# Second layer: rows beyond whole groups of 128 move from the first half's pass to the last pass

**Profiler page.** One profiled execution on the slowest core, in us unless ns is written; L12 is line 12 of the kernel. 1 busy time (PEld: TensorE's weight loads), 2 busy tenths in 40 slices (PEclk: granted clock), 3 DMA queues, 4 the chain that ended last, 5 costly groups with the idle time before them and its releaser, 6 DMA issues.

```text
span 1122.4 us, 30686 instructions
## 1 busy us (share of the span) xinstructions
PE 1074.4 (96%) x7894; PEld 1004.2 (89%) x7895; DVE 795.8 (71%) x1431; ACT 574.1 (51%) x1232; POOL 483.8 (43%) x529
## 2 busy tenths in 40 slices
PE   3999899999999999999999999999999999999996
PEld 3779799898999899999999999998998899999995
DVE  8996999999588754456666776555777885656663
ACT  2335245455545445446665444445776555555552
POOL 1000255656444355444454444444445544545451
PEclk9997799999999999999999999999999999999999
DMA  8437433333322333345564333325974544543420
GB/s 262 126 97 226 111 100 114 118 96 113 103 80 89 90 107 94 105 154 151 171 184 134 102 81 105 101 77 181 272 226 148 144 127 120 155 130 115 131 68 14
DMA packets 105064, 143.78 MB, mean 128 GB/s; under 512 B 27770, under 2 KB 82365, under 8 KB 104764
## 3 DMA queue, kind: packets, MB, share of 16 engines
q1 hardware_dynamic: 85612, 99.74, 30.4%
q0 software_dynamic: 19408, 43.53, 13.2%
HBM read 111.53 MB, written 34.99 MB: 131 GB/s over the span
## 4 chain that ended last, share of the span: by engine, by line
PE 76%; DVE 9%; issue 5%; DMA 5%; ACT 2%; DVEq 1%; ACTq 0%; SPq 0%; POOL 0%; POOLq 0%
PE ps_y L2012 19%; PE ps_y L2018 10%; PE ps_h L1949 8%; PE ps_h L1953 6%; PE ps_h L1950 6%; PE ps_h L1956 6%; PE ps_h L1937 4%; PE ps_h L1769 3%; PE ps_x L1926 2%; DMA prod<-y_rows 2%; PE ps_y L2039 2%; PE ps_x L1927 2%; DVE h_lo L1112 1%; DMA out_dram<-y,write_now 1%; DMA row<-in_moe_w_dram 1%
## 5 line engine op out<-in xcount | busy, mean ns | idle before, releaser
L2012 PE MATMUL ps_y<-w_hl,h_hi 128*128 128x400 f32 (+1 forms) x1344 | 370.3, 360 | 0.7 <-ACT h_hi L1581 0.7
L1112 DVE SCALAR_TENSOR_TENSOR h_lo<-ps_h,h_hi 128x512 fp32r<-128x512 f32 x404 | 258.7, 686 | 137.0 <-ACT h_hi L1581 131.9
L604 POOL DMA_INDIRECT row<-x_rows,read_now x200 | 229.2, 1146 | 281.5 <-issue 234.4
L1581 ACT ACTIVATE h_hi<-ps_h 128x512 fp32r<-128x512 f32 x370 | 202.8, 595 | 206.7 <-PE ps_h L1937 134.5
L2018 PE MATMUL ps_y<-w_hl,h_lo 128*128 128x200 f32 (+1 forms) x1344 | 294.0, 259 | 1.6 <-DVE h_lo L1112 1.5
L2012 PEld LDWEIGHTS ps_y<-w_hl,h_hi 128*128 128x128 f32 x1344 | 244.6, 188 | 0.9 <-ACT h_hi L1581 0.9
L2018 PEld LDWEIGHTS ps_y<-w_hl,h_lo 128*128 128x128 f32 x1344 | 235.6, 191 | 3.6 <-DVE h_lo L1112 3.5
L1949 PE MATMUL ps_h<-xa_hi,w1a_hi 128*128 128x256 f32 x672 | 202.9, 302 | 3.9 <-issue 1.7
L1953 PE MATMUL ps_h<-xa_lo,w1a_hi 128*128 128x256 f32 x672 | 190.6, 284 | 0.6 <-DVE xa_lo L1091 0.6
L1950 PE MATMUL ps_h<-xa_hi,w1a_lo 128*128 128x256 f32 x672 | 189.0, 281 | 0.0
L1956 PE MATMUL ps_h<-xb_hh,w1b_hl 128*128 128x256 f32 x672 | 188.1, 280 | 0.0
(11 more groups left out here) (247 smaller groups left out, 1648.7 us busy)
## 6 DMA issues: line engine op xcount, KB each, us to landing
w_raw<-in_moe_w_dram SPq DMA_DIRECT2D x32, 768.0 KB, 5.1
w1a_raw<-in_moe_w_dram SPq DMA_DIRECT2D x32, 512.0 KB, 3.5
w1b_raw<-in_moe_w_dram SPq DMA_DIRECT2D x64, 256.0 KB
x_rows<-tok SPq DMA_DIRECT2D x14, 512.0 KB, 3.3
x_rows<-tok SPq DMA_DIRECT2D x28, 256.0 KB
x_pad<-in_x_dram SPq DMA_DIRECT2D x2, 2688.0 KB, 10.5
row<-x_rows,read_now POOLq DMA_INDIRECT x200
x_pad<-y_rows SPq DMA_DIRECT2D x14, 200.0 KB
```

The source lines that it names most:

```text
L604: pool.indirect_dma_start(out=row[:, buffer, u, 0:XW if p < C else SCALED_W], out_offset=None, in_=x_rows[p], in_offset=bass.IndirectOffse ...
L1112: nc.vector.scalar_tensor_tensor(out=h_lo[:, i * GF:(i + 1) * GF, :], in0=ps_h[:, i, :].rearrange("p (f t) -> p f t", f=GF), scalar=0.0, i ...
L1581: act.activation(h_hi[:, i * GF:(i + 1) * GF, :], ps_h[:, i, :].rearrange("p (f t) -> p f t", f=GF), ACT.Relu).then_inc(h_hi_ready, 1)
L2012: nc.tensor.matmul(first, h_hi[:, i, cols], both_w, start=(i == 0), stop=False)
```

**Starting point.**

| | us |
|---|---|
| median of 3 runs (lowest, highest) | 1127.87 (1124.14, 1128.3) |
| span of the profiled execution | 1122.4 |
| TensorE matmul busy | 1074.4 (96%) |
| VectorE (DVE) busy | 795.8 (71%) |
| ScalarE (ACT) busy | 574.1 (51%) |
| GpSimd (POOL) busy | 483.8 (43%) |
| one gather of 128 rows on GpSimd's queue, L604, mean | 1.146 |
| one ScalarE step of h_hi, L1581, mean | 0.595 |

**Computes.**

```python
# 1: a causal filter of 7 taps per head, on x (2, 3584, 192)  ->  x (7168, 192)
# 2: mixture of 8 experts, the two best of each token
# 3: mixture of 8 experts, the best of each token alone:
def _moe2_ref(x, w_gate, w1, w2):
    N, D = x.shape                      # 7168, 192
    E = w_gate.shape[1]                 # 8; w1 is (8, 192, 1024), w2 (8, 1024, 192)
    logits = x @ w_gate
    expert_idx = np.argmax(logits, axis=1)
    probs = np.exp(logits - logits.max(-1, keepdims=True))
    probs /= probs.sum(-1, keepdims=True) + 1e-09
    gate_w = probs[np.arange(N), expert_idx]
    out = np.zeros((N, D), dtype=np.float32)
    for e in range(E):
        mask = expert_idx == e
        if not mask.any():
            continue
        h = np.maximum(x[mask] @ w1[e], 0.0)
        out[mask] = gate_w[mask, None] * (h @ w2[e])
    return out
```

**Patch.** Pass 2 rounds each expert's number of groups of 128 down instead of up (at least one group). The tokens that find no place there get a position far outside of all tiles (FAR), and pass 3 gives them places behind its own tokens of the same expert. For that, pass 3 marks two sets of tokens, its own and the carried ones, and its gathers read from one tensor that holds both halves. MARK of the last side work comes one step earlier and the marks are made in two steps.

```diff
--- before.py
+++ after.py
@@ -36,6 +36,7 @@
     XW = 2 * P
     SCALED_W = XW + 1
     NOWHERE = 4 * N
+    FAR = float(4 * P * P)
     BLOCK_T = 4
     NB = TP // BLOCK_T
     BLOCK = BLOCK_T * D
@@ -58,7 +59,9 @@
             return ctx.enter_context(nc.semaphore(name))
 
 
-        x_rows = [nc.dram_tensor(f"x_rows{p}", (S, XW if p < C else SCALED_W), F32, kind="Internal").ap() for p in range(PASSES)]
+        x_rows = [nc.dram_tensor(f"x_rows{p}", (S, XW), F32, kind="Internal").ap() for p in range(C)]
+        scaled_rows = nc.dram_tensor("scaled_rows", (N, SCALED_W), F32, kind="Internal").ap()
+        x_rows += [scaled_rows[c * S:(c + 1) * S, :] for c in range(C)]
         first_rows = nc.dram_tensor("first_rows", (SUB, P), F32, kind="Internal").ap()
         y_rows = nc.dram_tensor("y_rows", (2 * N, DE), F32, kind="Internal").ap()
 
@@ -85,7 +88,6 @@
         TOKEN_HALVES = (slice(0, TP * H // 2), slice(TP * H // 2, TP * H))
         taps = [sb(f"taps{c}", [P, TP * H, K]) for c in range(C)]
         noise_sb = sb("noise_sb", [P, TP * E])
-        AHEAD = 4
         stage_a = taps[0][:, :, :].rearrange("p a k -> p (a k)")[:, 0:2 * P].rearrange("p (t d) -> p t d", d=P)
         stage_b = taps[0][:, :, :].rearrange("p a k -> p (a k)")[:, 2 * P:2 * D].rearrange("p (t d) -> p t d", d=DR)
         turned_b_in = taps[0][:, :, :].rearrange("p a k -> p (a k)")[:, 2 * D:2 * D + P]
@@ -101,6 +103,9 @@
         share_exp = [noise_sb[:, :].rearrange("p (t e) -> p t e", e=E), lane[2]]
         narrow = [sb(f"narrow{i}", [P, TP]) for i in range(3)]
         count_sb = sb("count_sb", [P, 2, E])
+        place_base = sb("place_base", [P, E])
+        room = sb("room", [P, E])
+        carried = sb("carried", [P, E])
         tiles_f = sb("tiles_f", [P, E])
         tiles_end = sb("tiles_end", [P, E])
         tiles_before = sb("tiles_before", [P, 1])
@@ -154,6 +159,8 @@
         GATES_EARLY, TURNED_EARLY = 3, 5
         w2_more = sb("w2_more", [P, FC * P])
         w2_gates = sb("w2_gates", [P, E + 1, FC, E])
+        kept_hot = w2_more[:, 0:TP * E].rearrange("p (t e) -> p t e", e=E)
+        kept_rank, beyond = (w2_more[:, TP * (E + i):TP * (E + i + 1)] for i in range(2))
         early_place = (w2_more[:, :], row[:, 1, :, :].rearrange("p u w -> p (u w)")[:, 0:FC * DR])
         w2_staged = [*[early_place] * 4, *((x_pad[:, at:at + FC * P], x_pad[:, at + FC * P:at + FC * D])
                                            for at in range(PAD * D, PAD * D + 3 * FC * D, FC * D)), early_place]
@@ -283,29 +290,30 @@
 
 
 
-        COLS = (2, 2, AHEAD)
+        COLS = (2, 2, 4)
         FIRST = (0, 3, 2)
         LAST = tuple(FIRST[p] + TP // COLS[p] - 1 for p in range(PASSES - 1))
         SCORE = (LAST[0] + 2, LAST[1] + 1, LAST[2] + 1)
         COUNT = (SCORE[0] + 4, SCORE[1] + 1, SCORE[2] + 1)
-        MARK = (COUNT[0] + 2, COUNT[1] + 3, COUNT[2] + 3)
+        MARK = (COUNT[0] + 2, COUNT[1] + 3, COUNT[2] + 2)
         BATCH = 8
         FIRST_MARKS = 16
-        MARK_STEPS = (2, 1, 1)
+        GROUPS_MARKED = (2, 2, 1, 2)
+        MARK_STEPS = GROUPS_MARKED[1:]
         LIST = (MARK[0] + MARK_STEPS[0], MARK[1] + 2, MARK[2] + 2)
         STEPS = LIST[2] + 1
         SHARE_PARTS = 4
         assert all(LIST[p] - COUNT[p] >= SHARE_PARTS for p in (1, 2)) and TP % SHARE_PARTS == 0
-        LEAST = tuple(choices_of * S // T for choices_of in (2, 2, 1))
-        assert max(LIST[:2]) + 2 < 2 * S // T and TP % AHEAD == 0
+        LEAST = (2 * S // T, 2 * S // T, (S - E * (P - 1) + T - 1) // T)
+        assert max(LIST[:2]) + 2 < 2 * S // T and LAST[2] < LEAST[2] and TP % COLS[2] == 0
 
         def hots_before(p):
 
-            return sum(TP * choices(q) for q in range(p))
+            return sum(TP * GROUPS_MARKED[q] for q in range(p))
 
         def marks_before(p):
 
-            return 2 * TP // BATCH + sum(2 * choices(q) for q in range(1, p))
+            return 2 * TP // BATCH + sum(2 * GROUPS_MARKED[q] for q in range(1, p))
 
         def first_column(p, j, lag):
 
@@ -326,8 +334,7 @@
         def tile_bounds(eng, p, e):
 
             _, row_of = nc.values_load_multi_w_load_instructions(
-                table[p][0:1, bass.ds(e * 4, 4)], engines=[eng.engine], min_val=0, max_val=PASSES * MAXT,
-                skip_runtime_bounds_check_because="place() bounds them")
+                table[p][0:1, bass.ds(e * 4, 4)], engines=[eng.engine], min_val=0, max_val=PASSES * MAXT)
             return bounded(row_of)
 
         def bounded(row_of):
@@ -602,7 +609,7 @@
 
                 for u in range(SUB):
                     pool.indirect_dma_start(
-                        out=row[:, buffer, u, 0:XW if p < C else SCALED_W], out_offset=None, in_=x_rows[p],
+                        out=row[:, buffer, u, 0:XW if p < C else SCALED_W], out_offset=None, in_=x_rows[p] if p <= C else scaled_rows,
                         in_offset=bass.IndirectOffsetOnAxis(ap=rows_of[:, u:u + 1], axis=0)).then_inc(rows_loaded[buffer], 16)
 
             def gather_next(p):
@@ -874,13 +881,19 @@
 
             def count_tiles(p, step, v):
 
-                def parts(dst, src, n):
-
-                    step(v.tensor_scalar(dst, src, (n - 1) / 2, 1.0 / n, ALU.add, ALU.mult))
+                def parts(dst, src, n, up=1):
+
+                    step(v.tensor_scalar(dst, src, up * (n - 1) / 2, 1.0 / n, ALU.add, ALU.mult))
                     step(v.tensor_scalar(dst, dst, ROUNDER, None, ALU.add))
                     step(v.tensor_scalar(dst, dst, -ROUNDER, 1.0, ALU.add, ALU.max))
 
-                parts(halves[:, :], count_sb[:, 1, :], P)
+                if p == C + 1:
+                    step(v.tensor_tensor(count_sb[:, 1, :], count_sb[:, 1, :], carried[:, :], ALU.add))
+                parts(halves[:, :], count_sb[:, 1, :], P, -1 if p == C else 1)
+                if p == C:
+                    step(v.tensor_scalar(room[:, :], halves[:, :], float(P), None, ALU.mult))
+                    step(v.tensor_tensor(carried[:, :], count_sb[:, 1, :], room[:, :], ALU.subtract))
+                    step(v.tensor_scalar(carried[:, :], carried[:, :], 0.0, None, ALU.max))
                 parts(tiles_f[:, :], halves[:, :], SUB)
                 step(v.tensor_scalar(expert_base[:, :], tiles_f[:, :], float(SUB), None, ALU.mult))
                 step(v.tensor_tensor(halves[:, :], expert_base[:, :], halves[:, :], ALU.subtract))
@@ -888,18 +901,43 @@
 
             def give_places(p, step, v):
 
-                ks = slice(0, choices(p))
-                step(v.tensor_tensor(expert_base[:, :], tiles_end[:, :], tiles_f[:, :], ALU.subtract))
-                step(v.tensor_scalar(expert_base[:, :], expert_base[:, :], float(T), -1.0, ALU.mult, ALU.add))
-                step(v.tensor_tensor(expert_base[:, :], expert_base[:, :], count_sb[:, 0, :], ALU.add))
-                step(v.tensor_tensor(rank[:, :, :], rank[:, :, :], expert_base[:, :].unsqueeze(1).broadcast_to(wide), ALU.add))
-                for k, hot in enumerate((hot1, hot2)[ks]):
-                    step(v.tensor_tensor(d_lane[:, :, :], hot[:, :, :], rank[:, :, :], ALU.mult))
-                    step(v.tensor_reduce(pos[:, k, :], d_lane[:, :, :], AX, ALU.add))
+                def chosen_of(dst, hot, values):
+
+                    step(v.tensor_tensor(d_lane[:, :, :], hot[:, :, :], values, ALU.mult))
+                    step(v.tensor_reduce(dst, d_lane[:, :, :], AX, ALU.add))
+
+                def of_experts(buf):
+                    return buf[:, :].unsqueeze(1).broadcast_to(wide)
+
+                def out_of_tiles(dst, src, op):
+
+                    step(v.tensor_scalar(beyond[:, :], src, 0.0, FAR, op, ALU.mult))
+                    step(v.tensor_tensor(dst, dst, beyond[:, :], ALU.add))
+
+                step(v.tensor_tensor(place_base[:, :], tiles_end[:, :], tiles_f[:, :], ALU.subtract))
+                step(v.tensor_scalar(place_base[:, :], place_base[:, :], float(T), None, ALU.mult))
+                step(v.scalar_tensor_tensor(out=expert_base[:, :], in0=place_base[:, :], scalar=-1.0, in1=count_sb[:, 0, :],
+                                            op0=ALU.add, op1=ALU.add))
+                if p == C + 1:
+                    step(v.tensor_tensor(expert_base[:, :], expert_base[:, :], carried[:, :], ALU.add))
+                step(v.tensor_tensor(rank[:, :, :], rank[:, :, :], of_experts(expert_base), ALU.add))
+                chosen_of(pos[:, 0, :], hot1, rank[:, :, :])
+                if p < C:
+                    chosen_of(pos[:, 1, :], hot2, rank[:, :, :])
+                elif p == C:
+                    step(v.tensor_copy(kept_hot[:, :, :], hot1[:, :, :]))
+                    step(v.tensor_tensor(room[:, :], room[:, :], place_base[:, :], ALU.add))
+                    chosen_of(kept_rank[:, :], hot1, of_experts(room))
+                    step(v.tensor_tensor(kept_rank[:, :], pos[:, 0, :], kept_rank[:, :], ALU.subtract))
+                    out_of_tiles(pos[:, 0, :], kept_rank[:, :], ALU.is_ge)
```

(21 more changed lines are left out.)

**Estimate beforehand.** TensorE was taken to bound the kernel, so time follows number and kind of tiles. From 1128 us, 29 us of tiles less and 17 us of costs more gave 1116; predicted 1115 us, range 1102 to 1127.

**Outcome.** The edit cost 1.8% of the run time.

The kernel after takes 1144.34 us (median of 4 runs, 1143.68 to 1149.58) against 1127.15 us before (4 runs). The ratio on record is 1.0179, with a 95% interval of 1.0145 to 1.0213; the quotient of the two medians is 1.015. So it is slower, clear of the noise, by 17 to 20 us, and whether that is more or less than 2% stays open. 1115 us (1102 to 1127) was predicted.

A forecast was written before the change was run, and what follows sets the result against it.

The forecast's parts named there:

- The tile sum: Pass 2 and the last pass: 39 us of tiles go, 10 us return for two experts' extra groups, net 29 us.
- The terms set against the gain: End of pass 2, DVE's added steps and weight loading: 11, 3 and 3 us, together 17 us against the gain.
- The hole behind pass 2: End of pass 2: step 14 falls behind the last tile, TensorE waits for list, gathers, transposes and splits, 11 us.
- The work that DVE gets: Two already full tiles: some 15 more DVE steps, 0.4 us wide and 0.2 us narrow, 3 us.
- Waits for weights of one-tile experts: Pass 2: shorter experts leave less time to load and split weights, 3 us.
- The price of 3 us for a full tile that becomes a half one: Tiles of pass 2: 128 rows out of a full tile (9.9 us, half tile 6.8) give 3.1 us.
- The slow side: One-tile experts wait some 5 us each, clock falls between passes, three or four experts need another group: 1135 us; slower 0.08.

The follow-up runs named there:

- checks_pe: The kernel before with run-time checks of the tile table on TensorE's own loads alone, clamps on the other engines: 1153.94 us against 1124.46, ratio 1.0289.

**Why the prediction was wrong.**

The kernel was forecast to fall from 1128 to 1115 us (the forecast's own sum gives 1116) and took 1144.34 us.

**The tile sum was right.** The prediction said that pass 2 (first half of the second layer) loses four half tiles and turns four full ones into half ones (39 us), and that two experts need one more group in the last pass (10 us back). The changed kernel has 10 full and 4 half tiles in pass 2 where it had 14 and 4, and 16 full ones in pass 3 where it had 15: 29 us of tile work less. TensorE's matmul time fell by less: by 20 us in all, and by 11 over the four passes (957.6 to 946.2). In passes 0 and 1, with the same tiles, it rose by 2.9 and 2.8 us at a granted clock of 0.99 instead of 1.00; in pass 2 the granted clock was 0.91.

**The step that failed first was a cost left out of the sum: the run-time checks.** The diff takes away a `skip_runtime_bounds_check_because`, and the trace after shows 144 assertions on the loaded values on TensorE where the trace before shows none; the prediction put nothing for it. This is the largest single cause of the outcome. The kernel before with these checks alone took 1150.64 us against 1123.39 us, 27 us more; with the checks on TensorE's loads alone it took 1153.94 us against 1124.46, with the checks on all the other engines 1124.87 us. The changed kernel with clamps in their place took 1130.96 us, 13 us less than with the checks (18 us less over its four passes). They cost on the engine with the least slack (in the passes before, TensorE's matmuls took 957.6 of 973.7 us, DVE was busy for 679.1 and ScalarE for 524.2): each value takes a register instruction of 146 ns and an assertion of 18 ns, 144 times in all, and the idle time of TensorE's matmuls for which the profile shows nothing that they waited for (issue), ahead of a tile's first, rose from 1.7 us in 4 places to 16.9 us in 23. Behind the two longest of these, of 2.57 and 2.94 us at the changes to passes 1 and 2, matmuls soon came 0.21 us apart instead of 0.12, at a granted clock of 0.50 (463.4 to 465 us and 777.46 to 779). The two passes that carry nothing became 4.9 and 10.8 us longer.

**The terms set against the gain were too small.** With clamps in place of the checks the changed kernel was still 7 us slower than the one before (1130.96 against 1123.39 us). Up to 4 of these may be the clamps, which alone made a ratio of 1.0017 (0.9989 to 1.0046) and 978.1 against 973.7 us over the four passes; with the same clamps on both sides the changed kernel took 3 us more over its passes. Its gain of 29 us was eaten so:
- The hole behind pass 2 was put at 11 us. Its mechanism was right: 14 tiles against 15 steps of side work, and the list made behind the last tile. The last half tile together with the hole takes 24.3 us instead of 6.8, so it is 17.5 us, some of it the tile's own side work (TensorE was idle for 12.1 us at a stretch). The last store of the gate's shares was 3 us of it (storing them earlier brought the 24.3 to 21.6 us). The first tile behind it then took 12.2 us instead of 9.8, at a granted clock of 0.79, for which the sum had nothing.
- The work that DVE gets was put at 3 us, for some 15 small steps. These cost about 1 us. But the second set of marks, which the prediction never priced, costs 8.4 us: with nothing carried, pass 2 took 184.7 us with two sets and 176.3 us with one. The marks are 5 us more on DVE, in tiles in which it had almost no time left: in the first of them it was busy for 9.3 of 10.1 us without the new steps and for 14.5 of 15.4 with them.
- Waits for weights of one-tile experts were put at 3 us. One of them was 7.6 us in one profile: the second tile of pass 2 took 17.4 us instead of 9.8, with ScalarE idle for 6.9 us ahead of a split whose weights had not come, and its next copy of h behind that split. In other profiles of the changed kernel and its variants that wait was 1.8 and 4.4 us and the tile took 10.0 and 13.9, so 3 us was not far off.

**Half a tile is not worth its matmuls everywhere.** The price of 3 us for a full tile that becomes a half one was read in pass 1, from a tile without side work. With four full tiles made half ones and the number of tiles kept, pass 2 became shorter by 3.5 us and not by 12; those half tiles took 8.6 to 13.9 us. In the longest of them DVE was busy for 13.0 of 13.9 us with side work and splits, and TensorE for 8.6.

Added up for pass 2 with clamps in place of the checks, tile by tile from two profiles: the tiles alone, at 9.8 and 6.8 us, are worth 39 us. Of these 17.5 went into the last tile with its hole, 7.6 into the second tile, 3.5 into the full tile with the marks (13.6 us, where the tile of the same step was 10.1), and 1 into the rest, which leaves the 9.6 us that were measured (165.3 against 174.9 us). The 8.4 us of the second set do not stand beside these as a term of their own: they were measured with nothing carried, and here half of the marks' 10 us on DVE runs in the last tile. Pass 3 gives 11.9 us back: 9.7 for its full tile and 2.4 in its first tile, at the granted clock of 0.79. So the carrying is worth nothing before a single check is counted. The slow side that the prediction described (1135 us, by weights, clock and more groups) had two of the actual causes in it, with a chance of 0.08 for a slower kernel, but not the largest.

**What to carry to other kernels.**

Read every line of a diff for instructions on the engine that bounds the kernel, register code too: here a bounds check was two more instructions for each value, which cost nothing measurable on four other engines (ratio 1.0005) and 29 us on TensorE (1153.94 against 1124.46). Where a value must be kept in range there, clamps did it for next to nothing (ratio 1.0017).

Before tiles are taken out of a pass, ask what else is counted in them: side work that goes in steps of one tile, weights that are loaded during the expert before, splits that stand ahead of needed copies. And price a tile by its neighbours in the same pass, not by one from a stretch where nothing but the matmuls bounds it.

**What the runs showed of the hardware that was not expected.**

TensorE's granted clock fell after much shorter holes than the one between the passes. In `checks_pe`, at the change of pass with 2.57 us of idle time, the next matmuls of 256 columns were 0.21 us apart (granted clock 0.50 from 464.49 to 467 us); in the kernel before, after 0.28 us of idle time, they were 0.12 us apart (1.00 from 462.66 to 466). At the next two changes of pass in `checks_pe`, with 2.88 and 3.46 us of idle time, they were 0.21 us apart too: at once (0.50 from 778.45 to 780.5), and after the first four (0.50 from 959.5 to 962). With the checks on TensorE alone, matmuls took 8 us more over the four passes than with clamps (966.6 against 958.6). In the stretch of 15.5 us that holds the hole between the passes in the kernel after (929.20 to 944.71) the granted clock was 0.55.

A check of a loaded value on TensorE is a register instruction of 146 ns (median) and an assertion of 18 ns. With 144 of them on TensorE the four passes took 25 us more than with clamps (1003.3 against 978.1). The same checks on four other engines together (144 on ScalarE, 104 on SyncE, 16 each on VectorE and GpSimd) changed nothing measurable (ratio 1.0005, 0.997 to 1.004), though ScalarE has as many loads of these values as TensorE, 36.
